# The turning of h in a routed expert loop: eight copies inside SBUF and 32x32 squares on VectorE, in place of eight TensorE transposes

## What was changed

Relu of a half is followed, on ScalarE's queue, by four transfers from SBUF to SBUF. Each takes 128 of the half's columns and puts token 4i + a onto partition 32b + i, at place a of the row, in runs of 512 bytes. VectorE then transposes 32x32 squares from there into the same PSUM banks as before, one instruction for each half. The rows of w2 are ordered on the host to suit the order of h that this gives. TensorE's eight transposes for each tile are gone, with their semaphore waits; VectorE handles h of tile j+1 now in its turn of tile j, ahead of `scale_y(j)`. The buffer of the transfers (`h_q`) lies in `GS`, free by then.

```diff
+        h_q = [GS[:].bitcast(F32).rearrange("p b a t -> p (b a t)")[:, n * 512:(n + 1) * 512] for n in range(2)]
...
             def relu(t, n):
                 act.wait_ge(s_m1, 2 * t + n + 1)
                 if not (isinstance(t, int) and t == 0):
-                    act.wait_ge(s_th, 2 * t)
+                    act.wait_ge(s_hq[n], 16 * QT * t)
                 act.activation(h_sb[:, n * 512:(n + 1) * 512], ps_h1[n], ACT.Relu).then_inc(s_relu, 1)
+
+            def h_by_quarter(t, n):
+
+                act.wait_ge(s_relu, 2 * t + n + 1)
+                if not (isinstance(t, int) and t == 0):
+                    act.wait_ge(s_th, 2 * t + n - 1)
+                for b in range(QT):
+                    act.dma_start(h_q[n][b * QL:(b + 1) * QL, :].rearrange("i (a f) -> i a f", a=QT),
+                                  h_sb[:, n * 512 + b * P:n * 512 + (b + 1) * P]).then_inc(s_hq[n], 16)
...
             relu(0, 1)
             tile_x_high(1)
+            h_by_quarter(0, 0)
+            h_by_quarter(0, 1)
             exp_of(late_wide[0], 2)
             h_high(0)
             relu(1, 0)
+            h_by_quarter(1, 0)
             relu(1, 1)
+            h_by_quarter(1, 1)
             tile_x_high(2)
...
                 if ahead >= 1:
                     relu(j + 1, 0)
+                    h_by_quarter(j + 1, 0)
                     relu(j + 1, 1)
+                    h_by_quarter(j + 1, 1)
                 if ahead >= 2:
                     tile_x_high(j + 2)
...
+            def h_transposed(t):
+
+                for n in range(2):
+                    dve.wait_ge(s_hq[n], 16 * QT * t + 16 * QT)
+                    if not (isinstance(t, int) and t == 0):
+                        dve.wait_ge(s_tlo, 2 * t + n - 1)
+                    dve.transpose(ps_th[n].rearrange("p (k i a) -> p a k i", a=QT, i=QL),
+                                  h_q[n].rearrange("p (a k l) -> p a k l", a=QT, l=QL)).then_inc(s_th, 1)
...
             choose(EC, NCH, late, late_wide)
+            h_transposed(0)
             h_low(0)
             gate_parts(EC, NCH, late[2], late_wide[0], 2)
             route_tiles()
             tile_x_low(2)
...
             def tile(j, q, sc, ahead=2):
                 if ahead >= 1:
                     before, after = steer(j - 1), steer(j + 1)
-                h_low(j)
                 if ahead >= 1:
                     refill(j - 1, 1, before)
                 if ahead >= 2:
                     tile_x_low(j + 2)
                 if ahead >= 1:
                     refill(j + 1, 0, after)
+                    h_transposed(j + 1)
+                    h_low(j + 1)
                 scale_y(j, q, sc)
...
-            def h_transpose(t, last=False):
-                for n in range(2):
-                    pe.wait_ge(s_relu, 2 * t + n + 1)
-                    if not (isinstance(t, int) and t == 0):
-                        pe.wait_ge(s_tlo, 2 * t if last else 2 * t + n - 1)
-                    for k_ in range(4):
-                        last = pe.transpose(ps_th[n][:, k_ * P:(k_ + 1) * P],
-                                            h_sb[:, (4 * n + k_) * P:(4 * n + k_ + 1) * P], eye)
-                    last.then_inc(s_th, 1)
...
                 if ahead >= 1:
                     nvisit, npar = steer(j + 1)
                     mm1(j + 1, 0, nvisit, npar)
-                h_transpose(j, ahead == 0)
-                if ahead >= 1:
                     mm1(j + 1, 1, nvisit, npar)
...
-        "w2": np.ascontiguousarray(moe2_w2.reshape(E, GE, P, D).transpose(0, 2, 1, 3)).reshape(E, P, HALF),
+        "w2": np.ascontiguousarray(moe2_w2.reshape(E, 2, QT, KD, QL, D).transpose(0, 2, 4, 1, 3, 5)).reshape(E, P, HALF),
```

More of the change, by code:

```diff
@@ L56 @@
 SHIFT = P.bit_length() - 1
+QT = 4
+QL = P // QT
 T_DECAY = 0
@@ L290, in build @@
         s_m2, s_y = sem("mm2_done"), sem("y_scaled")
+        s_hq = [sem(f"h_half{n}_by_quarter") for n in range(2)]
         def at1(j):
@@ L1176, in _ @@
             late_indices()
+            h_transposed(1)
             h_low(1)
@@ L1181, in _ @@
             slot_gates()
+            h_transposed(2)
             h_low(2)
@@ L1207, in tile @@
                     refill(j + 1, 0, after)
+                    h_transposed(j + 1)
+                    h_low(j + 1)
                 scale_y(j, q, sc)
+            h_transposed(TA - 1)
             h_low(TA - 1)
@@ L1214, in _ @@
             flag = steer(TA)
+            refill(TA, 0, flag)
+            h_transposed(TA)
+            h_low(TA)
             scale_y(TA - 1, 1, 16)
-            refill(TA, 0, flag)
             with dve.Fori(TA // 2, NT0 // 2 - 1) as i:
@@ L1231, in _ @@
             ending(NT0)
-            h_low(final)
             dve.wait_ge(s_m2, final + 1)
@@ L1534, in _ @@
             last_logits()
-            h_transpose(0)
             mm1(1, 0, 0, 0)
@@ L1543, in _ @@
             slots_late()
-            h_transpose(1)
             mm1(2, 1, 0, 0)
@@ L1549, in _ @@
             mm1(3, 0, 0, 0)
-            h_transpose(2)
             mm1(3, 1, 0, 0)
@@ L1556, in _ @@
             mm1(4, 0, 0, 0)
-            h_transpose(3)
             mm1(4, 1, 0, 0)
```

## The computation

```python
def reference(q, k, v, moe_w_in, moe_w_out, moe2_w_gate, moe2_w1, moe2_w2):
    # q, k, v: (4, 8, 768, 64); linear attention with a decay per head
    for t in range(S):
        state = gamma * state + einsum('bhd,bhe->bhde', k[:, :, t], v[:, :, t])
        y[:, :, t] = scale * einsum('bhd,bhde->bhe', q[:, :, t], state)
    x = y as (3072, 512)
    h = x @ w_in                       # (3072, 2048)
    x = softplus(h) @ w_out            # (3072, 512)
    logits = x @ w_gate                # (3072, 8)
    expert_idx = argmax(logits)        # one expert of 8 for each token
    gate_w = softmax(logits)[expert_idx]
    for e in range(8):
        xe = x[expert_idx == e]
        h = maximum(xe @ w1[e], 0)     # (n, 1024)
        out[expert_idx == e] = gate_w * (h @ w2[e])
```

## The kernel as it stood

| | before |
|---|---|
| time, median of 3 runs | 1009.94 us (1009.11 to 1012.53) |
| the profiled execution's own time | 1011.04 us |
| its span in the trace | 1009.3 us |
| PE busy | 984.3 us, 98% |
| DVE busy | 495.3 us, 49% |
| ACT busy | 435.1 us, 43% |
| granted TensorE clock, mean | 0.995 |
| chain that ended last | PE 90%, DVE 4%, ACT 2% |

### One profiled run, no edit

One profiled execution on the slowest core, in us unless ns is written; L12 is line 12 of the kernel. 1 busy time (PEld: TensorE's weight loads), 2 busy tenths in 40 slices (PEclk: granted clock), 3 DMA queues, 4 the chain that ended last, 5 costly groups with the idle time before them and its releaser, 6 DMA issues.

```text
span 1009.3 us, 17631 instructions
## 1 busy us (share of the span) xinstructions
PE 984.3 (98%) x5968; PEld 852.7 (84%) x5969; DVE 495.3 (49%) x1003; ACT 435.1 (43%) x756; POOL 136.5 (14%) x171
## 2 busy tenths in 40 slices
PE   6999999999999999999999999999999999999995
PEld 5888888888888888898888988888888888888884
DVE  3653455455455456456366597554223424345553
ACT  2764444444543544534544546333223323335442
POOL 3012101001001001001000002021111211211210
PEclk9999999999999999999999999999999999999998
DMA  8523211112112012012021014146111212452830
GB/s 330 188 104 127 73 32 54 52 35 73 39 40 79 28 47 84 23 52 83 4 71 44 32 43 146 53 175 243 43 42 47 111 42 68 182 200 65 339 125 21
DMA packets 28774, 91.83 MB, mean 91 GB/s; under 512 B 4062, under 2 KB 4190, under 8 KB 23584
## 3 DMA queue, kind: packets, MB, share of 16 engines
q1 hardware_dynamic: 23904, 76.48, 21.4%
q0 software_dynamic: 4800, 14.42, 4.4%
HBM read 78.30 MB, written 13.89 MB: 91 GB/s over the span
## 4 chain that ended last, share of the span: by engine, by line
PE 90%; DVE 4%; ACT 2%; issue 2%; DMA 1%; DVEq 0%; POOL 0%; SPq 0%; ACTq 0%; POOLq 0%
PE ps L1357 25%; PE ps L1340 25%; PE ps L1446 16%; PE ps L1471 13%; PE ps L1253 3%; PE ps L1456 3%; PE ps L1261 2%; PE ps L1430 1%; PE ps L1278 1%; ACT W L692 1%; PE ps L1270 1%; DVE arena L859 1%; DMA arena<-x_rows,arena 1%; DMA arena<-table 1%; DVE W L1074 0%
## 5 line engine op out<-in xcount | busy, mean ns | idle before, releaser
L1357 PE MATMUL ps<-W,GS 128*128 128x512 f32 x1152 | 280.0, 396 | 1.8 <-DVE GS L848 1.8
L1340 PE MATMUL ps<-XS,W 128*128 128x384 f32 x1536 | 278.9, 336 | 2.1 <-DVE XS L811 1.6
L1340 PEld LDWEIGHTS ps<-XS,W 128*128 128x128 f32 x1536 | 269.4, 188 | 8.0 <-DVE XS L811 1.8
L1357 PEld LDWEIGHTS ps<-W,GS 128*128 128x128 f32 x1152 | 212.3, 188 | 51.0 <-issue 3.1
L1446 PE MATMUL ps<-W,XS 128*128 (+1 forms) x696 | 172.4, 397 | 2.4 <-DVE XS L1078 2.4
L844 DVE SCALAR_TENSOR_TENSOR arena<-ps,arena 128x384 f32<-128x384 f32 x128 | 71.1, 556 | 204.3 <-ACT arena L642 204.2
L1471 PE MATMUL ps<-W,XS 128*128 (+1 forms) x696 | 165.7, 393 | 1.2 <-DVE XS L1084 1.2
L638 ACT ACTIVATE arena<-ps 128x384 f32<-128x384 f32 x128 | 62.8, 490 | 221.7 <-PE ps L1340 189.0
L1446 PEld LDWEIGHTS ps<-W,XS 128*128 128x128 f32 x696 | 129.3, 190 | 29.7 <-issue 4.5
L1471 PEld LDWEIGHTS ps<-W,XS 128*128 128x128 f32 x696 | 128.5, 188 | 27.0 <-issue 1.4
L859 DVE CUSTOM_DVE_ANT_0 arena<-arena 128x512 bf16<-128x512 f32 x168 | 118.3, 743 | 0.0
(11 more groups left out here) (167 smaller groups left out, 591.9 us busy)
## 6 DMA issues: line engine op xcount, KB each, us to landing
arena<-w SPq DMA_DIRECT2D x32, 1024.0 KB, 6.3
arena<-kT SPq DMA_DIRECT2D x24, 256.0 KB, 2.9
arena<-qT SPq DMA_DIRECT2D x24, 256.0 KB, 3.3
arena<-v SPq DMA_DIRECT2D x24, 256.0 KB, 4.3
arena<-k SPq DMA_DIRECT2D x24, 256.0 KB, 4.4
x_rows<-arena SPq DMA_DIRECT2D x24, 256.0 KB, 4.9
arena<-w_out SPq DMA_DIRECT2D x4, 1024.0 KB, 5.0
arena<-w_in SPq DMA_DIRECT2D x3, 1024.0 KB, 5.0
```

The lines of the kernel that those rows point to most:

```text
L1340: last = pe.matmul(ps_h[g % 2], w_in_s[a][:, g // 4, k_, (g % 4) * P:(g % 4 + 1) * P], xs[half][b][:, k_, :], start=(k_ == 0 and a + b == ...
L1357: last = pe.matmul(ps_x[s], GS[:, g % 2, a, s * P:(s + 1) * P], w_out_s[b][:, g, :], start=(g == 0 and a + b == 0), stop=(g == GF - 1 and ...
```

## Timing with the edit

Run time went up by 7.2%.

| | before | after |
|---|---|---|
| time, median (4 runs each, taken together) | 1011.24 us | 1083.68 us (1081.38 to 1086.33) |
| ratio, 95% interval | | 1.0718 (1.0682 to 1.0754) |
| the profiled execution's own time | 1011.04 us | 1081.38 us |
| span in the trace | 1009.3 us | 1079.6 us |
| PE busy | 984.3 us | 990.8 us |

The account below looks back on a forecast made before the run. The prediction took TensorE to set the pace in the expert stage. From 1009.9 us it took off 29 for the transposes and added 5 (split tiles), 2.5 (first tile) and 2 (last tile): 990.4, forecast as 990.5 us, range 980 to 1004.

Parts of the forecast that it names:

- What TensorE is relieved of: Expert stage: eight transposes of h per tile leave TensorE, about 1.0 us in each of 29 tiles, 29 us gained.
- The new chain of h in an ordinary tile: Ordinary tile: relu, transfers, VectorE transposes, high and low parts take some 7 us, fitting the 14.4 us before mm2.
- Tiles with a split: Seven tiles with a split of w1: VectorE reaches the transposes late, 0 to 2 us lost each, 5 us in all.
- First and last tiles: First tile: VectorE waits for transfers, 2 to 3 us lost; last tile: uncovered chain, mm2 waits some 2 us more.
- The way to the other side: Issues over 1 us each on ScalarE, or slow transfers, set tile time: 12.6 us gives 1021 us; slower, chance 0.09.

## Review

### Why the prediction was wrong

The prediction forecast 990.5 us, 980 to 1004, and the kernel took 1083.7. The main cause is the issuing of eight transfers for each tile on ScalarE's own queue. Each issue holds ScalarE's stream for 0.62 us (median of 232), 5.0 us for a tile, and in that stream relu, the high part of the next x (without which the next tile's first product, `mm1`, can't start) and the weight splits come one after the other. With the issues moved to SyncE and the transfers, their bytes and VectorE's order left as they were, the kernel took 1025.6 us, 58 of the 72 us less. With the issues alone added to the kernel before, TensorE's transposes kept and no result of the transfers used, it took 1069.3 us, 58 more than 1010.9.

- **What TensorE is relieved of: right in kind, a little high in size.** The prediction took 1.0 us for each of 29 tiles. With the issues moved to SyncE an ordinary tile went from 12.24 to 11.36 us, 0.88 less, or 25.5 us for 29 tiles. In the changed kernel itself it was 11.55: already there the first half of `mm1`, relu, four issues, relu, four issues, high and low part of x and the next `mm1` closed a ring longer than TensorE's work.
- **The new chain of h in an ordinary tile (7 us into a room of 14.4): it fitted, but was longer.** VectorE's transposes took the forecast 0.7 us each. The chain from the first relu to the low part of h took 10.8 us: a transfer lands 2.7 us after its issue, but the issues go out one after the other, in two groups of 2.5 us, and VectorE comes to the transposes only behind the low part of x. Moreover the chain that was followed was that of h alone. The step that failed is that the x of the next tile, whose high part stands behind the issues on ScalarE, was not followed at all.
- **Tiles with a split: the step that failed most.** It was priced at 0 to 2 us in each of seven tiles, those with a split of w1, 5 us in all; seven more with a split of w2 were left out. In the profile after, a tile with a split of w1 took 17.06 us in place of 12.24 and the one behind it, with a split of w2, 21.09 in place of 13.09. On ScalarE a tile of the latter kind is split (3.7), relu, four issues, relu, four issues, high part of x, and in one of them TensorE waited 5.4 us for its low part. All tiles but the twelve ordinary ones together lost 69 us, the first five with 7.6 among them.
- **The lower clock was in no term.** After a wait of 4 us, 24 matmuls took 7.34 us in place of 5.71, at a granted clock of 0.63 of 2.4 GHz over their first 2 us and 0.81 over the rest; after the 9.5 us ahead of the last tile the clock was 0.50, that is 1.2 GHz, over their first 2.4 us, and they took 8.51. TensorE's busy time from 640 us on rose from 355.7 to 362.6 us though the transposes had left: 6.9, and the 25.5 of work that is gone, put some 32 us down to matmuls at the lower level (an estimate from these rows). Its idle time rose by 63.8 us (1079.6 - 990.8 against 1009.3 - 984.3). The Trainium skill, "TensorE: Matmul & The Clock Gate", in "What's actually happening", says that how busy the array has been recently sets its clock, and names two states of it, 1.2 and 2.4 GHz. This trace agrees, with 0.50 straight after the long wait and 1.00 in undisturbed stretches.
- **First and last tiles: right in kind, too small.** The prediction had 2.5 us for the start and 2 for the end. The wait that it foresaw at the start came out at 2.8 us, but the first five tiles took 67.0 us in place of 59.4, 7.6 more. The last tile's wait was to grow by 2 us and went from 1.18 to 9.47, and with its slow matmuls the end cost 9.5. With the eight issues on SyncE that wait was still 8.07 us, and with two on SyncE 3.04, about the 3.2 that had been forecast: what the term lacked is the time that eight such transfers take one after the other.
- **The way to the other side: right cause, wrong threshold.** The prediction held that issues of over 1 us each would be needed for a slower kernel, since it weighed them against ScalarE's free time in a tile. Each took 0.62 us, and ScalarE stayed below half busy by the page, but the page doesn't count issues, and what decided was what stood behind them. (The 1021 us that it gave for 24 tiles of 12.6 us doesn't follow from them alone: 24 times 0.36 us on 1009.9 makes 1018.5.) The Trainium skill, "DMA: Bandwidth & Descriptors", says in "Issuing engines are not separate DMA queues" that starting DMAs from several engines saves only the sequencer's time for it, which is usually small beside the DMA itself. The runs agree that transfers don't get faster by it: they landed in 3.0 us (median) when SyncE issued them and in 2.7 when ScalarE did. But the time saved wasn't small for ScalarE, 5.0 us in every tile.

Two rivals were tried. The longest wait of the profile is the one for `scale_y`, VectorE's scaling of a tile's output (34.0 us in all); putting that ahead of the transposes made 1090.7 us, as the wait passed to the low part of h. The bytes can't be the main cause either: two transfers from ScalarE with the same bytes took 1017.2 us, and with eight whose results nobody reads the kernel took the 1069.3 us above.

What is left of the missing gain: with eight issues from SyncE the kernel was still 1.5% slower than before, with VectorE waiting 82.7 us for transfers issued one after the other. With two of the same bytes from SyncE it took 1005.5 us (ratio 0.9946, 0.9927 to 0.9965), some 5 us better than before, where 25.5 had been taken off TensorE. Both kernels with two transfers leave out the move between quarters of partitions, without which h isn't in the order that w2 is laid out for, so they price the issues and are no replacement for the eight. In the last run tiles with a split still took 12.3 us and more in place of 11.36. VectorE's transposes and low parts follow its part of the split there, and ScalarE waited 11.9 us for weights that were loaded in another order; how much of the rest either is wasn't isolated.

### What to carry to other kernels

A transfer issued from a computing engine is an instruction of that engine: count its time (0.62 us here), and list what stands behind it in the same stream, for the tiles with extra work above all, since the page's busy share leaves it out. Moving work off the engine that sets the pace pays only if nothing on its way makes it wait; a wait of 4.0 us here cost another 1.6 in slow matmuls. If copies must be issued each tile, look first for an engine with nothing else to do (58 us here), and then for fewer and larger ones, if the order that is wanted can be had with them; no run here shows that it can.

### What the runs showed of the hardware

- The time of an issue did not grow with the bytes: 64 KB in runs of 512 B took 0.62 us on ScalarE's queue and 0.60 on SyncE's, 256 KB in runs of 2 KB took 0.47 on either (medians of 232, 228, 58 and 57 records). Each of these transfers has 128 runs.
- VectorE's transposition of 32x32 squares, 128x512 fp32 from SBUF into PSUM in strides, took 0.72 us, against 0.68 for the low part of h before and 0.75 for `scale_y`, both of that shape.
